# The first pair's query copy, ScalarE's order in the attention loop, and the routing's list operations

## What was changed

For pair 0, two ScalarE copies take the place of the DMA's second copy of q1T, and its first loads wait less for memsets. In the attention steps that follow a high part (i = 1, 3, 5), ScalarE normalises one tile more, between the high part and the exponential, and the next step has none to do at its beginning. In the routing the running maximum is taken in two levels (within a tile of 128 rows, then over the tiles before it); the lane one-hots are made tile by tile by an operation with one input tensor and a scalar per partition; a conversion and a few list operations are gone; and the denominators and probabilities are worked out later.

```diff
-        def load_heads(eng, src, dst, hp, par):
+        def load_heads(eng, src, dst, hp, par, zeroes=0):
...
+            ge(eng, s_zero, zeroes)
             eng.dma_start(dst[0:TAIL, par, NJ - 1, :, :],
...
-            second_copy(0, 0)
             load_expert(0, 0)
...
                 if i == 0:
                     pe.wait_ge(s_xfree, (hp + 1) * len(PREP))
-                    pe.wait_ge(s_dup[par], (hp // 2 + 1) * 32)
+                    if isinstance(hp, int) and hp == 0:
+                        pe.wait_ge(s_first, 2)
+                    elif par == 0:
+                        pe.wait_ge(s_dup[0], (hp // 2) * 32)
+                    else:
+                        pe.wait_ge(s_dup[1], (hp // 2 + 1) * 32)
...
-            for j in range(NJ):
-                mm = pe.transpose(scores[0:B, 0, :, :].rearrange("p a c -> p (a c)")[:, j * P:(j + 1) * P],
-                                  code[:, :].rearrange("p (b j) -> p b j", j=NJ)[:, :, j], ident[:, :])
-            mm.then_inc(s_ct, 1)
+            pe.transpose(scores[0:TT, 0, 0, 0:P], code[:, :], ident[:, :]).then_inc(s_ct, 1)
             pe.wait_ge(s_last, 1)
-            for j in range(NJ):
-                mm = pe.transpose(scores[:, 1, 0, j * B:(j + 1) * B], codeT[:, j * P:(j + 1) * P], ident[0:B, 0:B])
-            mm.then_inc(s_lt, 1)
+            pe.transpose(scores[:, 1, 0, 0:TT], codeT[:, :], ident[0:TT, 0:TT])
+            pe.matmul(scores[:, 1, 0, TT:2 * TT], codeT[:, P - 1:P].broadcast_to([TT, P]), ident[0:TT, 0:TT],
+                      start=True, stop=True).then_inc(s_lt, 1)
...
-                pe.wait_ge(s_where, t // NJ + 2)
+                pe.wait_ge(s_where, t + 2)
...
+            act.wait_ge(s_xhi, HI_STEPS)
+            act.copy(q1T[B_ROWS, 0, 0:S], q1T[A_ROWS, 0, 0:S]).then_inc(s_first, 1)
+            act.copy(q1T[A_ROWS, 0, TAIL_B:], q1T[B_ROWS, 0, TAIL_B:]).then_inc(s_first, 1)
+
+            LONG_STEPS = (SLOT["k"] + 1, SLOT["q"] + 1, SLOT["tails"])
...
-                    if has_prev if i < 3 else has_tiles:
+                    taken = has_prep and i - 1 in LONG_STEPS
+                    if not taken and (has_prev if i < 3 else has_tiles):
                         normalise(*back(hp, i, par, 3))
...
+                    if has_prep and i in LONG_STEPS and (has_prev if i < 2 else has_tiles):
+                        normalise(*back(hp, i, par, 2))
                     if has_tiles and i < NT - 1:
                         exp_tile(hp, i + 1, par)
...
+            dve.wait_ge(s_ct, 1)
+            dve.tensor_tensor_scan(codeT[:, :], one[0:TT, 0:1].broadcast_to([TT, P]), scores[0:TT, 0, 0, 0:P], 0.0,
+                                   ALU.mult, ALU.max).then_inc(s_last, 1)
+            dve.wait_ge(s_lt, 1)
+            link(dve.tensor_tensor_scan(carried[:, 1:TT], one[:, 0:1].broadcast_to([P, TT - 1]),
+                                        scores[:, 1, 0, TT:2 * TT - 1], 0.0, ALU.mult, ALU.max))
+            link(dve.tensor_tensor(last_i[:, :], scores[:, 1, 0, 0:TT], carried[:, :], ALU.max))
+
+            link(dve.scalar_tensor_tensor(chosen[:, :], last_i[:, :], E - 1, padded[:, :], ALU.bitwise_and, ALU.bitwise_or))
+            dve.tensor_tensor(onehot[:, :, :], wide(chosen[:, :]),
+                              from0[:, :].unsqueeze(1).broadcast_to([P, TT, E]), ALU.is_equal).then_inc(s_oh, 1)
             dve.wait_ge(s_ex, 1)
...
-            link(dve.tensor_tensor(t8[:, :, :], onehot[:, :, :], ex[:, :, :], ALU.mult))
-            link(dve.tensor_reduce(prob[:, :], t8[:, :, :], AX.X, ALU.add))
-            link(dve.tensor_tensor(prob[:, :], prob[:, :], den[:, :], ALU.mult))
...
-            link(dve.tensor_reduce(slot_f[:, :], t8[:, :, :], AX.X, ALU.add))
-            dve.tensor_copy(slot_at[:, :], slot_f[:, :]).then_inc(s_pos, 1)
+            with nc.allow_low_precision(reason="one whole number among zeroes"):
+                dve.tensor_reduce(slot_at[:, :], t8[:, :, :], AX.X, ALU.add).then_inc(s_pos, 1)
...
-            for b in range(B):
-                ts = slice(b * NJ, (b + 1) * NJ)
-                dve.tensor_tensor(in_lane[:, ts, :], lane[:, :].unsqueeze(1).broadcast_to([P, NJ, P]),
-                                  to_lane[:, ts].unsqueeze(2).broadcast_to([P, NJ, P]), ALU.is_equal).then_inc(s_where, 1)
-            link(dve.tensor_copy(prob_part[:, 0, :], prob[:, :]))
+            for t in range(TT):
+                dve.tensor_scalar(in_lane[:, t, :], lane[:, :], to_lane[:, t:t + 1], None, ALU.is_equal).then_inc(s_where, 1)
+            link(dve.tensor_tensor(t8[:, :, :], onehot[:, :, :], ex[:, :, :], ALU.mult))
             dve.wait_ge(s_perm, 1)
             dve.tensor_scalar(from_row[:, :], pvo[:, 0:MT], float(N // 2), None, ALU.add).then_inc(s_from, 1)
+            link(dve.tensor_reduce(prob[:, :], t8[:, :, :], AX.X, ALU.add))
+            link(dve.tensor_tensor(prob[:, :], prob[:, :], den[:, :], ALU.mult))
+            link(dve.tensor_copy(prob_part[:, 0, :], prob[:, :]))
```

More of the change, by code:

```diff
@@ L150, in build @@
         best = sb(route, "best", [P, TT])
-        slot_f = sb(route, "slot_f", [P, TT])
+        carried = sb(route, "carried", [P, TT])
+        padded = sb(route, "padded", [P, TT], I32)
         slot_at = sb(route, "slot_at", [P, TT], I32)
@@ L155, in build @@
         last_i = sb(route, "last_i", [P, TT], I32)
-        chosen = sb(route, "chosen", [P, TT])
+        chosen = sb(route, "chosen", [P, TT], I32)
         prob = sb(route, "prob", [P, TT])
@@ L162, in build @@
         valid = sb(route, "valid", [P, TT])
-        from1 = sb(route, "from1", [P, E])
+        from0 = sb(route, "from0", [P, E])
         down8 = sb(route, "down8", [P, E])
@@ L188, in build @@
         before = sb(early, "before", [P, P], F16)
-        codeT = sb(early, "codeT", [B, NJ * P])
+        codeT = sb(early, "codeT", [TT, P])
+        sb(early, "spare", [P, (NJ - 1) * P])
         early.close()
@@ L237, in build @@
         s_dup = [sem("s_dup0"), sem("s_dup1")]
+        s_first = sem("s_first")
         s_xfree = sem("s_xfree")
@@ L412, in load_expert @@
                 load_half(half, w[bass.ds(e, 1), :, :].rearrange("e (c p) f -> p (e c) f", p=P))
+            load_heads(sp, q_h, q_raw, 0, 0, 1)
+            sp.dma_start(tau_sb[:, :], tau.unsqueeze(0).broadcast_to([P, 1])).then_inc(s_tau, 16)
             sp.wait_ge(s_zero, 3)
-            load_heads(sp, q_h, q_raw, 0, 0)
-            sp.dma_start(tau_sb[:, :], tau.unsqueeze(0).broadcast_to([P, 1])).then_inc(s_tau, 16)
             load_v(0, 0)
@@ L488, in threshold @@
                 pool.tensor_tensor(thr[:, m:m + 1], neg_tau[:, :], negm[:, m:m + 1], ALU.subtract).then_inc(s_thr, 1)
-            for x, step, start, down in ((from1, [[1, E]], 1, 0), (down8, [[-1, E]], E, 0), (tile_row, [[P, MT]], 0, 0),
-                                         (place8, [[0, B], [E * P, NJ]], E + 1, E), (lane, [[1, P]], 0, 0),
+            for x, step, start, down in ((from0, [[1, E]], 0, 0), (down8, [[-1, E]], E, 0), (tile_row, [[P, MT]], 0, 0),
+                                         (place8, [[NJ * E * P, B], [E * P, NJ]], 2 * E, E), (lane, [[1, P]], 0, 0),
                                          (tile_no, [[1, MT]], 0, 0), (row_id, [[S, B], [P, NJ]], -(N // 2), 1),
@@ L497, in _ @@
             pool.memset(valid[:, :], 1.0).then_inc(s_rconst, 1)
+            pool.memset(padded[:, :], 0).then_inc(s_rconst, 1)
+            pool.memset(carried[:, 0:1], 0.0).then_inc(s_rconst, 1)
             pool.memset(go_on[:, :], 1.0).then_inc(s_rconst, 1)
@@ L500, in _ @@
             pool.memset(before[:, :], 0.0).then_inc(s_rconst, 1)
-            pool.wait_ge(s_rconst, 13)
+            pool.wait_ge(s_rconst, 15)
             pool.memset(first[0:1, :].rearrange("p (b j) -> p b j", j=NJ)[:, :, 0:1], 1.0).then_inc(s_rconst, 1)
             pool.memset(go_on[:, :].rearrange("p (e t) -> p e t", t=TT)[:, :, 0:1], 0.0).then_inc(s_rconst, 1)
-            pool.wait_ge(s_rconst, 15)
+            pool.wait_ge(s_rconst, 17)
+            pool.memset(padded[TAIL:P, :].rearrange("p (b j) -> p b j", j=NJ)[:, :, NJ - 1:NJ], E).then_inc(s_rconst, 1)
             pool.memset(valid[TAIL:P, :].rearrange("p (b j) -> p b j", j=NJ)[:, :, NJ - 1:NJ], 0.0).then_inc(s_rconst, 1)
-            pool.wait_ge(s_rconst, 16)
+            pool.wait_ge(s_rconst, 19)
             pool.tensor_tensor(row_id[:, :], row_id[:, :], valid[:, :], ALU.mult).then_inc(s_rconst, 1)
@@ L713, in _ @@
             score_tile(0, 0, 0)
-            pe.wait_ge(s_small, 48)
             def last_columns(group):
@@ L778, in step @@
                         logits(hp - 1)
+                    if not has_prev and i == 7:
+                        pe.wait_ge(s_small, 48)
             steps(pe, step)
             pe.wait_ge(s_code, 1)
-            for j in range(NJ):
-                mm = pe.transpose(scores[0:B, 0, :, :].rearrange("p a c -> p (a c)")[:, j * P:(j + 1) * P],
```

(20 more changed lines are left out.)

## The program it belongs to

```python
scores = scale * np.matmul(q, k.transpose(0, 1, 3, 2))           # 4 batches, 8 heads, 576 x 64
thresh = np.max(scores, axis=-1, keepdims=True) - tau
scores = np.where(scores >= thresh, scores, -1e9)                # then softmax, and attn @ v
...
for s in range(S):                                               # x: (4, 576, 512), 8 experts
    fresh_e = int(np.argmax(logits[b, s]))
    if s == 0 or local_gate[b, s] < 0.5:
        e = fresh_e
    else:
        e = prev_e if prev_e >= 0 else fresh_e
    prev_e = e
    h = np.maximum(x[b, s] @ w1[e], 0.0)
    out[b, s] = p[e] * (h @ w2[e])                               # p: softmax of the logits
...
xn = (x - mu) / np.sqrt(var + 1e-06) * g_ln
return x + np.maximum(xn @ w_ch1, 0.0) @ w_ch2
```

## Where the time went without the edit

| what | us |
|---|---|
| median of 3 runs (1170.18 to 1171.83) | 1170.28 |
| profiled execution: its own time | 1170.34 |
| profiled execution: span of the trace | 1168.6 |
| TensorE busy in the span (95%) | 1114.5 |
| VectorE busy (45%) | 521.1 |
| ScalarE busy (36%) | 415.3 |
| GpSimd busy (29%) | 342.7 |
| first score product starts at | 16.39 |
| one normalising operation of ScalarE (L970), 128x64 | 0.31 |
| one high part (L979), 64x512 | 0.58 |
| logits complete, routing begins (L1249) at | 413.99 |
| first expert product (L821) starts at | 438.55 |

### One profiled run, no edit

One profiled execution on the slowest core, in us unless ns is written; L12 is line 12 of the kernel. 1 busy time (PEld: TensorE's weight loads), 2 busy tenths in 40 slices (PEclk: granted clock), 3 DMA queues, 4 the chain that ended last, 5 costly groups with the idle time before them and its releaser, 6 DMA issues.

```text
span 1168.6 us, 20521 instructions
## 1 busy us (share of the span) xinstructions
PE 1114.5 (95%) x6856; PEld 1007.6 (86%) x6857; DVE 521.1 (45%) x1173; ACT 415.3 (36%) x819; POOL 342.7 (29%) x346
## 2 busy tenths in 40 slices
PE   4999999999999939999999999999999999999996
PEld 4999999999999927888888888898989989898995
DVE  5777777777777672232222323360322214031110
ACT  3776777767777621121111112330211102021110
POOL 1222222200000019588769995000101010010000
PEclk9999999999999959999999999999999999999998
DMA  8222232222231417946355545000101010010000
GB/s 233 55 62 51 51 74 67 61 51 51 71 71 39 156 45 253 342 144 232 127 197 180 185 147 171 35 21 19 37 10 45 1 36 18 18 36 9 19 1 27
DMA packets 101921, 100.65 MB, mean 86 GB/s; under 512 B 62784, under 2 KB 72000, under 8 KB 101376
## 3 DMA queue, kind: packets, MB, share of 16 engines
q1 hardware_dynamic: 88896, 71.31, 20.2%
q0 software_dynamic: 4880, 16.00, 4.4%
q10 hardware_dynamic: 8112, 12.89, 3.5%
HBM read 73.43 MB, written 22.03 MB: 82 GB/s over the span
## 4 chain that ended last, share of the span: by engine, by line
PE 90%; DVE 2%; issue 2%; ACT 2%; POOL 0%; DVEq 0%
PE pvo L669 13%; PE ptr L656 6%; PE scores L907 6%; PE scores L909 6%; PE scores L908 6%; PE scores L821 4%; PE ptr L821 4%; PE scores L823 4%; PE ptr L823 4%; PE scores L822 4%; PE ptr L822 4%; PE scores L646 3%; PE scores L647 3%; PE bankx L821 3%; PE pvo L821 3%; PE bankx L823 3%
## 5 line engine op out<-in xcount | busy, mean ns | idle before, releaser
L669 PE MATMUL pvo<-v_raw,pT 128*128 128x64 f32 (+1 forms) x1440 | 184.1, 275 | 8.0 <-ACT x_pair L970 7.3
L669 PEld LDWEIGHTS pvo<-v_raw,pT 128*128 128x128 f32 x1440 | 172.2, 192 | 21.2 <-issue 19.5
L1146 DVE SCALAR_TENSOR_TENSOR p_sb<-scores,thr,e_sb 128x576 f32<-128x576 f32 x144 | 117.8, 818 | 75.0 <-ACT e_sb L945 72.7
L1109 ACT ACTIVATE hTc<-scores 128x384 fp32r<-128x384 f32 x96 | 46.7, 491 | 253.6 <-PE scores L909 248.4
L907 PE MATMUL scores<-xnT,w_hl 128*128 128x384 f32 x384 | 129.4, 337 | 0.0
L908 PE MATMUL scores<-xnT,w_hl 128*128 128x384 f32 x384 | 129.3, 337 | 0.0
L909 PE MATMUL scores<-xnT,w_hl 128*128 128x384 f32 x384 | 129.3, 337 | 0.0
L552 POOL TENSOR_TENSOR w_hl<-w_raw,w_hl 128x4096 fp32r<-128x4096 f32 x14 | 126.7, 9052 | 1.1
L945 ACT ACTIVATE e_sb<-scores,negm 128x576 f32<-128x576 f32 x144 | 106.9, 742 | 55.2 <-DVE negm L1137 52.5
L488 POOL TENSOR_TENSOR thr<-neg_tau,negm 128x1 f32<-128x1 f32 x144 | 27.3, 190 | 331.4 <-DVE negm L1137 331.4
L622 POOL DMA_INDIRECT out<-xm x18 | 17.7, 983 | 361.0 <-DVE xm L1445 361.0
(11 more groups left out here) (211 smaller groups left out, 2094.3 us busy)
## 6 DMA issues: line engine op xcount, KB each, us to landing
w_raw<-in_moe_w SPq DMA_DIRECT2D x16, 2048.0 KB, 9.4
w_raw<-in_moe_w_ch SPq DMA_DIRECT2D x4, 2048.0 KB, 9.0
y_sorted<-y_sb ACTq DMA_DIRECT2D x25, 256.5 KB, 3.4
x_sorted<-ring SPq DMA_DIRECT2D x23, 256.0 KB, 5.7
xg<-x_sorted ACTq DMA_DIRECT2D x23, 256.0 KB, 5.8
q1T<-q1T SPq DMA_DIRECT2D x32, 144.0 KB, 2.4
q_raw<-in_q SPq DMA_DIRECT2D x32, 128.0 KB, 2.4
v_raw<-in_v SPq DMA_DIRECT2D x32, 128.0 KB, 2.4
```

Source lines behind the costliest of these rows:

```text
L669: mm = pe.matmul(pvo[:, 0:width], pT[:, (par + i) % 2, c, :], v_raw[:, par, c, heads, :].rearrange("p h d -> p (h d)"), start=(c == 0), st ...
L1146: dve.scalar_tensor_tensor(p_sb[:, i % 3, 0:S].rearrange("p (a c) -> p a c", **two), scores[:, (par + i) % 2, :, 0:HALF], thr[:, m:m + 1], ...
```

## A guess before measuring

In the pairs TensorE was taken as the bound. Start 4.5, pairs 6 and routing 2.3 us summed to 12.8 us saved, giving 1157.5 us, with 8 chances in 10 for 1153 to 1164 us.

## Measured

Change in run time: -1.1%.

The kernel after took 1157.65 us (1157.47 to 1157.87), the kernel before in the same comparison 1170.32 us: ratio 0.9888, 95% interval 0.9872 to 0.9903, or 12.7 us less.

The account below looks back on a forecast made before the run.

Parts of the forecast that it names:

- the start: Up to the first score product: ScalarE copies replacing the DMA, and loads with fewer waits, save 4.5 us.
- the pairs: Attention pairs: normalising before the exponential lets value products start earlier, 0.4 us per pair kept, 6 us.
- the routing: Routing stretch: earlier one-hot, removed conversion and cheaper lane one-hots, less later probability operations, keep 2.3 us.
- three steps: In each of 15 pairs: normalising stands before the exponential, 0.31 us each, freeing pvo earlier but delaying the exponential.
- The way to end slower: Pairs: maximum, exponential and masking set the pace; 45 later exponentials cost 13.9 us, giving 1177 us; slower had chance 0.04.
- the copies: Start: two ScalarE copies of 64x576 replace the DMA, so the first score product starts 4.3 us earlier.
- the earlier loads: Start: loads that no longer wait for the memsets add perhaps 0.2 us.
- the one-hot by expert: Routing: the one-hot stands 2.25 us earlier through a shorter scan, fewer transposes and denominator operations off the path.
- the conversion: Routing: removing a conversion gives 0.2 us.
- the probabilities moved behind from_row: Routing: three probability operations behind from_row, ahead of the probability product before the first expert tile, cost 0.75 us more.
- the lane one-hots: Routing: twenty short operations at 0.09 to 0.19 us each replace 3.02 us, gaining about 0.6 us.

## Afterwards

### Why the prediction was right, and where its steps were off

The prediction gave 1157.5 us, the measurement 1157.65. That they are 0.15 us apart is luck: the terms for the start and the pairs were too low by 0.6 and 1.0 us, that for the routing too high by 1.4 us (timed runs of each part alone).

*The main cause of the outcome.* The largest part is ScalarE's order in the pairs. With that order alone the kernel took 1163.82 us against 1170.79, 7.0 us less, and the pairs' stretch fell from 397.6 to 391.1 us. The prediction counted 0.4 us per pair, 6 us; measured are 0.43 us per pair with the order alone (6.5 us by 15) and 0.46 in the kernel after. The mechanism was the one named, that ScalarE frees the value products' PSUM bank earlier: with the order alone TensorE's idle time ahead of the value products fell from 8.0 to 4.9 us, and the idle time of its weight loads there from 21.2 to 15.2 us, for 1.8 us more of VectorE's wait for the exponential (72.7 to 74.5). The 3.1 us of the products alone are less than half of the 6.5; the 6.0 us of their weight loads come near it.

*Which of the three steps.* The prediction spoke of three steps in each pair without telling them apart. With the new order in one step alone, the one that handles the second half of the keys, the pairs' stretch was 391.7 us: 5.9 of the 6.5 us. The other two take 0.27 us more out of the step in which the last 64 rows of keys and queries are split. In every second pair TensorE then loses about as much at the end of the pair, in part to a normalising operation that stands behind the exponential; in the pairs between it keeps some 0.2 us (23.96 against 24.17 us). So the gain isn't a sum over places.

*The way to end slower* was that the later exponential sets the pace. It can, only not in these steps: with the same move made in every step ScalarE waited 48.8 us for value products instead of 9.5, TensorE waited 0.6 us per pair for a late copy of VectorE's, and two pairs in a row at full clock took 24.52 us each, against 24.07 with the move in three steps and 24.58 before. That is the whole gain given back, some 0.45 us per pair, but no more than that. The time of that run, 1190.5 us, says more of the clock: in six spells of 3 to 10 us the granted clock fell to 0.50, and TensorE was busy 20.1 us longer for the same products.

In the three steps of the change something covers the delay. In two of them ScalarE's copy of a high part fills the time until the value product ends, and VectorE's low part (1.4 us) keeps it from masking much sooner anyway. In the third ScalarE does wait, 0.48 us in the pair read here, but the exponential still starts at 104.05, 0.04 us behind the maximum that VectorE, late from its low part, delivers at 104.01. That this cover is what the other steps lack was read from the time lines and not tried by itself.

*The start* was put at 4.5 us, 4.3 for the copies and 0.2 for the earlier loads. The first product came 4.29 us earlier in the kernel after; with the start's part alone it came 4.5 us earlier and the kernel took 1165.66 us, 5.1 us less. The wait of 7.67 us for the DMA was the one named. The copies took 0.67 us each (0.65 by the estimate) and ended 0.05 us behind VectorE. The loads were issued 0.7 to 1.0 us earlier, but the first transposes began only 0.1 us earlier (6.26 instead of 6.36 us), and 0.3 us earlier with the start's part alone (6.07). What the prediction passed over is that 2.5 of the 7.67 us were a place in SyncE's queue: the copy could have been issued at 10.66 us and was issued at 13.19. The earlier start did nothing for the pairs, which took 397.5 us with it alone.

*The routing* was put at 2.3 us, and this is the step that failed in size. Its stretch gave 1.4 us (24.56 to 23.18 us), and with the routing's part alone the kernel took 1169.87 us, 0.9 us less, with an interval that reaches no change. Of its terms, the one-hot by expert came 2.07 us earlier (2.25 forecast), the conversion gave 0.2 (0.2), and the probabilities moved behind from_row cost 0.73 (0.75). The term that was mis-sized is the lane one-hots: twenty short operations were taken for 0.6 us less than four long ones, at 0.09 to 0.19 us each, and cost 0.2 us more (from the first of them to from_row 3.70 us instead of 3.50). They start 0.163 us apart (413.10 to 416.19 us, 19 intervals). With the four wide operations put back, and the rest of the routing as after, from_row was ready 0.2 us sooner.

The Trainium skill (VectorE: DVE Perf Modes, the section on the TRN2 errata) says that operations out of SBUF pay a fixed cost per instruction, so that many small ones pay it many times. The trace agrees in kind, though its two forms differ in their inputs too: 0.163 us for 128 columns, 0.74 us for 640 (the four wide ones start 0.735 us apart). The Trainium skill's formula there, 58 cycles and a quarter of the columns at 0.96 GHz, would make an estimate of 0.094 us; the measured 0.163 us is longer, and decides.

The three parts alone give 5.1 + 7.0 + 0.9 = 13.0 us by the medians, and together 12.7: they add up, as they lie in stretches that follow one another.

### What to carry to other kernels

- Where an engine feeds two others in turn, move the operation that frees a buffer ahead of the one on the other engine's loop first in steps where that loop is late for another reason. The same move gained 7.0 us in three steps of a pair, and made in all nine it gave that back at full clock. Before a slow run is put down to its waits, part its time by the granted clock: here about 20 of 26 us were the clock.
- Try one place before three. The first removed wait can bring nearly the whole gain (5.9 of 6.5 us); what the others free is then in part taken back at the next wait. That is seen only if the length of each step is read through a whole period, which here is two pairs: in one of them all is taken back, in the other it is not.
- Read a transfer's wait from both ends, when its data was ready and when it was issued: of the start's 7.67 us, 2.5 were the issue's place in a queue.
- Don't cost a row of small operations by the smallest gap seen between two others: here the real gap, 0.163 us, turned a forecast gain of 0.6 us into a loss of 0.2.

### What the runs showed of the hardware that was not expected

- TensorE's granted clock fell although it was busy for 97 to 98% of each stretch of the pairs. With the move in every step six spells of 3 to 10 us ran at 0.50 (1.2 GHz), which made 0.91 to 0.97 of the mean; with the move in three steps, where TensorE was busy for 99% of the 100 us stretches, it stayed at 1.00. Each spell began some 1 to 2 us behind an idle time of TensorE of 0.6 us, and after others like it there was none. In each of the two traces the rest of the kernel took 730.3 us. It rests on one profiled execution, so whether the waits brought the falls is not shown.
- A VectorE comparison of 128x128 f16 with one tensor input and a scalar per partition started every 0.163 us (0.250 us each by the profile): 1.27 ns a column, against 1.15 for the form of 640 columns with two tensor inputs: fewer inputs didn't make up for shorter rows.
